# Attention, soft MoE and feed-forward in one program: a twelfth weight block, and token turnings by quarters of the columns

### What is the reference?

```python
# attention: batch 2, 8 heads, 768 positions, head_dim 64
mask = q_bucket[:, :, :, None] == k_bucket[:, :, None, :]
scores = np.where(mask, scale * np.matmul(q, k.transpose(0, 1, 3, 2)), -1000000000.0)
attn = softmax(scores)
x = np.matmul(attn, v).transpose(0, 2, 1, 3).reshape(1536, 512)

# soft MoE: 8 experts, 4 slots each, F = 1024
logits = x @ phi                                  # 1536 x 32
d = softmax over tokens of logits
slot_input = (d.T @ x).reshape(8, 4, 512)
for e in range(8):
    slot_out[e] = np.maximum(slot_input[e] @ w1[e], 0.0) @ w2[e]
c = softmax over slots of logits
x = c @ slot_out

# feed-forward, 512 -> 2048 -> 512
h = x @ w_in
out = (h * np.tanh(log1p(exp(h)))) @ w_out
```

### What does the change do?

It makes one more weight block, block 11, out of the last 16 KB of each partition of the tokens `x_nat`, free once the slot inputs are made. To have room, `xT` shrinks from all 512 columns to two buffers of 128 columns each; a group of turnings is now 512 tokens with 128 columns, and the logits are added up quarter by quarter between the turnings. `hid_t`, `so_part` and `c_hi` move to other places. At the tail of attention all of the last head's weighings now come ahead of the turning of the last head but one, and the first quarters' turnings come between and behind the last two heads' turnings. VectorE makes the selection tiles ahead of the last two norms instead of behind them. SyncE loads `w2_4` once the last weighing is done instead of after the logits, `w2_5` after the slot inputs instead of after the first expert pair's first layer, and the last four matrices after `hid_done` 1 and 2 instead of also waiting for `so_done` 1. GpSimd's cut of `w_out` waits for other layers, as the places of its outputs are exchanged.

```diff
--- before.py
+++ after.py
@@ -142,9 +142,9 @@
         assert top[0] <= ring_at
 
         blocks = [ring_at + 3 * BLOCK + n * BLOCK for n in range(5)] + [ring_at + n * BLOCK for n in range(3)]
-        blocks += [late_at, late_at + BLOCK, late_at + 2 * BLOCK]
-        W1_BLOCK, W1_NTH = (0, 2, 4, 5, 8, 9, 2, 1), (1, 1, 1, 1, 1, 1, 2, 2)
-        W2_BLOCK, W2_NTH = (1, 3, 6, 7, 10, 0, 3, 4), (1, 1, 1, 1, 1, 2, 2, 2)
+        blocks += [late_at, late_at + BLOCK, late_at + 2 * BLOCK, late_at - BLOCK]
+        W1_BLOCK, W1_NTH = (0, 2, 4, 5, 8, 9, 0, 2), (1, 1, 1, 1, 1, 1, 2, 2)
+        W2_BLOCK, W2_NTH = (1, 3, 6, 7, 10, 11, 4, 5), (1, 1, 1, 1, 1, 1, 2, 2)
 
         r_at = [ring_at]
         qn0 = sb("qn0", [P, T, 2, D], at=r_at)
@@ -167,17 +167,15 @@
         si_t = sb("si_t", [P, C, NS], at=s_at)
         so_t = sb("so_t", [P, C, NS], at=s_at)
         hid = [sb(f"hid{n}", [P, DM], at=s_at) for n in range(2)]
-        hid_t = [sb(f"hid_t{n}", [P, 4, 4, E // 2, SPE], at=s_at) for n in range(E // 2)]
-        so_part = sb("so_part", [P, DM], at=s_at)
-        c_hi = sb("c_hi", [P, TOK], F32R, at=s_at)
-        assert s_at[0] <= x_at[0] + 4 * 2 * B * T * HALF
+        so_part = sb("so_part", [P, DM], at=[x_at[0]])
+        assert s_at[0] <= blocks[11]
 
         w1_sb = [sb(f"w1_{e}", [P, C, F], at=[blocks[W1_BLOCK[e]]]) for e in range(E)]
         w2_sb = [sb(f"w2_{e}", [P, FC, DM], at=[blocks[W2_BLOCK[e]]]) for e in range(E)]
         w_in_sb = sb("w_in_sb", [P, C, F2], at=[blocks[6]])
 
-        xT = sb("xT", [P, C, TOK], at=[blocks[10]])
         c_at = [blocks[10] + BLOCK]
+        xT = sb("xT", [P, 2, TOK], at=[c_at[0]])
         c_pack = sb("c_pack", [P, TOK], F32R, at=c_at)
         cn4 = sb("cn4", [P, NT, 4 * NS], at=c_at)
         cs = sb("cs", [P, 3 * NT], at=c_at)
@@ -199,8 +197,14 @@
 
         dT = sb("dT", [P, LW], at=l_at)
         dn = sb("dn", [P, NT, NS], at=l_at)
+        h_at = [early_at]
+        hid_t = [sb(f"hid_t{n}", [P, 4, 4, E // 2, SPE], at=h_at) for n in range(E // 2)]
+        assert h_at[0] <= l_at[0]
+        h_at = [l_at[0]]
         cn = sb("cn", [P, NT, NS], at=l_at)
-        assert l_at[0] <= ring_at
+
+        c_hi = sb("c_hi", [P, 512], F32R, at=h_at)
+        assert max(l_at[0], h_at[0]) <= ring_at
 
         m_at = [blocks[10]]
         m_hi = sb("m_hi", [P, F2], F32R, at=m_at)
@@ -209,7 +213,7 @@
 
         wo_raw = [sb(f"wo_raw{n}", [P, NF // 2, DM], at=[blocks[8 + n]]) for n in range(2)]
         wo_lo = [sb(f"wo_lo{n}", [P, NF // 2, DM], F32R, at=[blocks[8 + n]]) for n in range(2)]
-        wo_hi = [sb(f"wo_hi{n}", [P, NF // 2, DM], F32R, at=[blocks[(5, 0)[n]]]) for n in range(2)]
+        wo_hi = [sb(f"wo_hi{n}", [P, NF // 2, DM], F32R, at=[blocks[(0, 5)[n]]]) for n in range(2)]
         UW = 2 * 512
         f_at = [blocks[1]]
         fe = [sb(f"fe{n}", [P, UW], at=f_at) for n in range(2)]
@@ -234,17 +238,17 @@
             "q_paired k_paired")
         qk_in, v_in = sems("qk_in0 qk_in1"), sems("v_in0 v_in1")
         block_in = sems("block_in0 block_in1 block_in2 block_in3 block_in4 block_in5 block_in6 block_in7 "
-                        "block_in8 block_in9 block_in10")
+                        "block_in8 block_in9 block_in10 block_in11")
         const_in, ops_in = sems("const_in0 const_in1 const_in2"), sems("ops_in0 ops_in1 ops_in2")
         (t_done, t_copied, hi_done, lo_done, hashed, bits_done, bits_scaled, keys_done, max_done, shifted, exp_done,
          p_turned, p_by_act, pv_done, o_copied, o_turned, den_done, rden_done, normed) = sems(
             "t_done t_copied hi_done lo_done hashed bits_done bits_scaled keys_done max_done shifted exp_done "
             "p_turned p_by_act pv_done o_copied o_turned den_done rden_done normed")
         w_in_in, wo_in = sems("w_in_in0 w_in_in1 w_in_in2 w_in_in3"), sems("wo_in0 wo_in1 wo_in2 wo_in3")
-        (x_transposed, xt_by_act, xt_by_dve, logits_done, d_max_done, d_exp_done, d_transposed, dn_done, l_copied,
+        (x_transposed, xt_by_act, xt_by_dve, chunk_done, logits_done, d_max_done, d_exp_done, d_transposed, dn_done, l_copied,
          l_transposed, max_turned, fit_sub_done, fit_exp_done, fit_done, d_part_done, d_sum_done, c_max_done, c_exp_done, c_norm_done, c_transposed, c_packed,
          si_done, si_copied, sit_done, sit_copied, banks_zero, ones_made, rep_made) = sems(
-            "x_transposed xt_by_act xt_by_dve logits_done d_max_done d_exp_done d_transposed dn_done l_copied "
+            "x_transposed xt_by_act xt_by_dve chunk_done logits_done d_max_done d_exp_done d_transposed dn_done l_copied "
             "l_transposed max_turned fit_sub_done fit_exp_done fit_done d_part_done d_sum_done c_max_done c_exp_done c_norm_done c_transposed c_packed si_done si_copied "
             "sit_done sit_copied banks_zero ones_made rep_made")
         (hid_clear, hid_done, relu_done, hidt_done, hidt_copied, so_done, so_copied, sot_done, sot_copied, parts_done, parts_copied, hw_done, mhi_copied,
@@ -309,6 +313,10 @@
         def x_cols(g):
 
             return x_nat[:, g // 4, :, D * (g % 4):D * (g % 4 + 1)]
+
+        def x_third(n):
+
+            return xT[:, n // 3 % 2, 512 * (n % 3):512 * (n % 3) + 512]
 
         NSB, NUN = TOK // 512, NF // 2
 
@@ -456,16 +464,16 @@
             load_w1(4)
             sp.wait_ge(pv_done, G - 1)
             load_w1(5)
-            sp.wait_ge(logits_done, 1)
+            sp.wait_ge(pv_done, G)
             load_w2(4)
+            sp.wait_ge(si_done, 1)
+            load_w2(5)
 
             sp.wait_ge(hid_done, 1)
-            load_w2(5)
             load_w1(6)
-            sp.wait_ge(so_done, 1)
             load_w1(7)
+            sp.wait_ge(hid_done, 2)
             load_w2(6)
-            sp.wait_ge(hid_done, 2)
             load_w2(7)
             sp.wait_ge(so_done, 2)
             for n in range(4):
@@ -551,8 +559,10 @@
             for ep in range(E // 2):
                 gp.memset(hid_t[ep][:, :, :, :, :], 0.0).then_inc(hid_clear, 1)
 
-            pool.wait_ge(so_done, 3)
+            pool.wait_ge(hid_done, E // 2)
             for n in range(4):
+                if n == 2:
+                    pool.wait_ge(so_done, E // 2)
                 pool.wait_ge(wo_in[n], 16)
                 f = slice(4 * (n % 2), 4 * (n % 2) + 4)
                 gp.tensor_scalar(wo_hi[n // 2][:, f, :], wo_raw[n // 2][:, f, :], 1.0, 0.0, ALU.mult, ALU.add
@@ -651,8 +661,9 @@
 
             for n in range(0, NT, 2):
                 act.wait_ge(x_transposed, n + 1)
-                sc.copy(xT[:, :, n * P:(n + 1) * P], banks[n % 4].rearrange("p (c t) -> p c t", c=C)
-                        ).then_inc(xt_by_act, 1)
+                if n // 3 >= 2:
+                    act.wait_ge(chunk_done, n // 3 - 1)
+                sc.copy(x_third(n), banks[n % 4]).then_inc(xt_by_act, 1)
             act.wait_ge(d_max_done, 1)
             sc.activation(dT[:, :], banks[4][:, 0:LW], ACT.Exp, bias=neg_max[:, :], accum_out=d_sum[:, :]
                           ).then_inc(d_exp_done, 1)
@@ -813,8 +824,6 @@
                     norm(piece[1])
                 if T * h + s + LEAD < T * G:
                     row_max(T * h + s + LEAD)
-            norm(G - 2)
-            norm(G - 1)
 
             link(ve.tensor_reduce(sel4[:, :], ident[:, :].rearrange("p (g s) -> p s g", g=4), AX.X, ALU.add))
             for ep in range(E // 2):
@@ -823,10 +832,19 @@
                                       ident[:, :].rearrange("p (e n s) -> p e s n", e=2, n=2)[:, :, rows, :],
                                       AX.X, ALU.add))
             ve.tensor_copy(sel_rep[:, :, :], sel4[:, :].unsqueeze(1).broadcast_to([P, 4, NS])).then_inc(rep_made, 1)
-            for n in range(1, NT, 2):
+
+            def copy_third(n):
+
                 dve.wait_ge(x_transposed, n + 1)
-                ve.tensor_copy(xT[:, :, n * P:(n + 1) * P], banks[n % 4].rearrange("p (c t) -> p c t", c=C)
-                               ).then_inc(xt_by_dve, 1)
+                if n // 3 >= 2:
+                    dve.wait_ge(chunk_done, n // 3 - 1)
+                ve.tensor_copy(x_third(n), banks[n % 4]).then_inc(xt_by_dve, 1)
+
+            norm(G - 2)
+            copy_third(1)
+            norm(G - 1)
+            for n in range(3, NT, 2):
+                copy_third(n)
 
             dve.wait_ge(xt_by_act, NT // 2)
             dve.wait_ge(xt_by_dve, NT // 2)
@@ -880,8 +898,8 @@
 
                     f = slice(512 * ep, 512 * ep + 512)
                     dve.wait_ge(c_transposed, ep + 1)
-                    link(ve.tensor_copy(c_hi[:, f], banks[7]))
-                    ve.scalar_tensor_tensor(out=c_pack[:, f], in0=c_hi[:, f].bitcast(F32), scalar=neg_lo_c[:, :],
+                    link(ve.tensor_copy(c_hi[:, :], banks[7]))
+                    ve.scalar_tensor_tensor(out=c_pack[:, f], in0=c_hi[:, :].bitcast(F32), scalar=neg_lo_c[:, :],
                                             in1=banks[7], op0=ALU.mult, op1=ALU.add).then_inc(c_packed, 1)
```

(49 more changed lines are left out.)

### What did one profiled run look like?

How to read it: one execution, slowest core, us unless ns; L and a number is a source line. 1 busy time by engine, 2 the same in 40 slices (tenths; PEclk the granted TensorE clock), 3 DMA queues, 4 the chain that set the end, 5 groups by cost and what they waited for, 6 DMA issues and landing times.

```text
span 504.4 us, 7297 instructions
## 1 busy us (share of the span) xinstructions
PE 451.3 (89%) x2631; PEld 306.6 (61%) x2631; DVE 306.8 (61%) x505; ACT 303.4 (60%) x462; POOL 128.5 (25%) x87
## 2 busy tenths in 40 slices
PE   4589999999999999999987979927988799989995
PEld 3466666676766667666653222306867588868884
DVE  5255565655556565566545311199999978896841
ACT  3377777787777778777831100337637847774750
POOL 2050404031030402100000000084424625554560
PEclk9699999999999999999999898877999999998999
DMA  9797956598478987686284399940000200020002
GB/s 197 158 189 156 197 130 148 115 366 174 107 160 220 318 169 241 130 259 236 73 334 167 143 406 386 385 182 1 0 0 1 83 0 1 0 80 3 0 0 83
DMA packets 50944, 75.66 MB, mean 150 GB/s; under 512 B 24833, under 2 KB 27777, under 8 KB 50817
## 3 DMA queue, kind: packets, MB, share of 16 engines
q1 hardware_dynamic: 50408, 73.85, 51.1%
q10 hardware_dynamic: 504, 1.39, 1.2%
HBM read 51.45 MB, written 3.15 MB: 108 GB/s over the span
## 4 chain that ended last, share of the span: by engine, by line
PE 71%; DVE 13%; DMA 6%; issue 4%; ACT 4%; ACTq 1%; DVEq 0%
PE unit L331 29%; PE o_acc L331 23%; PE unit L1040 14%; DMA w<-in_moe_w 4%; DVE g L925 3%; DVE fe L906 3%; DVE fu L914 2%; PE o_acc L1006 2%; ACT fr L703 1%; PE o_acc L1068 1%; DVE wo_lo L893 1%; PE unit L1111 1%; ACT fr L705 1%; DVE nmax L776 1%; DMA turned<-in_q 1%
## 5 line engine op out<-in xcount | busy, mean ns | idle before, releaser
L776 DVE TENSOR_REDUCE nmax<-unit 128x1 f32<-128x768 f32 x96 | 91.8, 956 | 89.9 <-PE unit L331 89.0
L603 ACT ACTIVATE probs<-unit,shift,keep 128x768 f32<-128x768 f32 x96 | 95.5, 995 | 52.6 <-DVE shift L779 52.6
L331 PE MATMUL unit<-op 128*128 128x512 f32 (+1 forms) x384 | 93.7, 367 | 4.3 <-DMA op<-bit 4.3
L568 POOL TENSOR_TENSOR g_lo<-g,g_hi 128x1024 fp32r<-128x1024 f32 x24 | 72.3, 3012 | 80.3 <-ACT g_hi L696 80.3
L1040 PEld LDWEIGHTS unit<-ident,probs 128*128 128x128 f32 x576 | 63.7, 142 | 38.2 <-ACT probs L603 22.6
L1040 PE MATMUL unit<-ident,probs 128*128 128x128 f32 x576 | 83.0, 281 | 4.4 <-ACT probs L603 4.1
L612 ACT COPY turned<-unit 128x768 f32<-128x768 f32 x96 | 76.5, 797 | 0.7 <-PE unit L1040 0.7
L331 PE MATMUL o_acc<-turned,vn 128*64 128x384 f32 x384 | 72.1, 498 | 0.0
L331 PEld LDWEIGHTS unit<-op 128*128 128x128 f32 x384 | 60.1, 195 | 13.9 <-issue 8.9
L925 DVE TENSOR_TENSOR g<-fv,fr 128x1024 f32<-128x1024 f32 x24 | 45.0, 1874 | 4.2 <-ACT fr L705 4.2
L518 POOL TENSOR_SCALAR cuts<-qk_t 128x768 fp32r<-128x768 f32 x14 | 11.7, 838 | 138.7 <-ACT qk_t L595 107.0
(11 more groups left out here) (139 smaller groups left out, 561.5 us busy)
## 6 DMA issues: line engine op xcount, KB each, us to landing
w<-in_moe_w SPq DMA_DIRECT2D x16, 2048.0 KB, 10.7
op<-cuts SPq DMA_DIRECT2D x31, 384.0 KB
op<-cuts SPq DMA_DIRECT2D x31, 192.0 KB
w_in_sb<-in_moe_w_in SPq DMA_DIRECT2D x4, 1024.0 KB, 14.7
wo_raw<-in_moe_w_out SPq DMA_DIRECT2D x4, 1024.0 KB, 14.5
vn<-in_v SPq DMA_DIRECT2D x8, 384.0 KB, 3.3
out_x<-stage SPq DMA_DIRECT2D x12, 256.0 KB, 2.3
qn<-in_q SPq DMA_DIRECT2D x14, 192.0 KB, 4.4
```

The lines of the kernel that those rows point to most:

```text
L331: return nc.tensor.matmul(out_, lhsT, rhs, start=start, stop=stop, skip_group_check=True)
L568: gp.tensor_tensor(g_lo[n % 2][:, :], g[n % 2][:, :], g_hi[n % 2][:, :].bitcast(F32), ALU.subtract).then_inc(g_lo_done, 1)
L603: sc.activation(probs[i % 3][:, :], unit("S", i)[:, 0:S], ACT.Exp, bias=shift[:, g % 4, t:t + 1], scale=keep[:, g % 4, t:t + 1], accum_out ...
L776: ve.tensor_reduce(nm, unit("S", i)[:, 0:S], AX.X, ALU.max, negate=True).then_inc(max_done, 1)
```

### How long did it take before?

| | before |
|---|---|
| time, median of 3 runs | 503.17 us (501.81 to 1118.07) |
| profiled execution: its time, its span | 506.48 us, 504.4 us |
| mean granted TensorE clock | 0.959 |
| PE busy | 451.3 us (89%) |
| DVE busy | 306.8 us (61%) |
| ACT busy | 303.4 us (60%) |
| POOL busy | 128.5 us (25%) |
| DMA moved | 75.66 MB, mean 150 GB/s |

### Did it help?

Change in run time: -1.5%.

The changed kernel takes 494.68 us (median of 4 runs, 494.61 to 495.95) against 502.49 us for the kernel before. The ratio is 0.9846, with a 95% interval of 0.9822 to 0.987. Measured again beside other runs of the kernel before it was 0.9817 (0.9781 to 0.9854). The change saves 7.8 us by the first pair of medians (7.1 if the one run of 1118.07 us is left out of the kernel before) and 8.6 us by the second, 494.69 against 503.32 us. The ratios and their intervals leave out executions more than 1.5% above the fastest of their kernel, here that one and a run of 507.44 us in one experiment.

What follows compares the result with a forecast made beforehand. One TensorE chain bounds the kernel up to the first expert layer, then TensorE's expert matmuls and weight transfers side by side; the smaller of their gains (8.0, 7.5) sets the end: 503.2 - 7.7 = 495.5 us, between 492.0 and 499.5.

Steps and rivals of the forecast that it cites:

- The tail: End of attention to the logits: TensorE starts 1.1 us earlier, works almost without a gap; gain about 2.1 us.
- The stream: Weight transfers behind the first expert layer: one 5.4 us block leaves, start 2.1 us earlier; end comes 7.5 us earlier.
- TensorE's waits: Expert layers: a 3.87 us wait, the longer layer behind it (5.15 against 3.62) and 0.52 us go; 8.0 with the 2.1.
- TensorE's layers and the transfers both lead into the feed-forward stage, which stays as it is: Behind the experts: VectorE paces an unchanged stage; the end moves by the smaller gain, 7.5 us or a little more.
- The named way to the other side: Expert layers: small idle pieces keep TensorE's clock low; seven layers cost 10.7 us more, kernel takes 506 us.

Runs made afterwards that it cites:

- one experiment: The changed kernel with only the load of `w2_5` made to wait again for the first expert pair's first layer: 501.51 us, ratio 0.9946.

### Why was the prediction right, and which term was mis-sized?

**The main cause.** The kernel became about 8 us faster, 494.7 us, for two reasons that add up. The larger one is the start of a stream of transfers. The last five expert matrices and the 8.4 MB of weights of the feed-forward stage come as one unbroken stream of about 49 us. TensorE waited for expert matrices in it (3.87 and 4.32 us ahead of the fourth first layer in two profiles of the kernel before, not at all in the changed one), and GpSimd, which cuts the output weights for the feed-forward stage, waits for its last part. The change issues the first load of this stream, `w2_5`, when the slot inputs are done, 6.3 us ahead of the end of the first expert pair's first layer, where it was issued before. With the new block and the early loads but the old tail of attention the kernel took 497.25 and, measured again, 498.6 us against 503.1 and 503.3 us (ratios 0.9847 and 0.9891). With the new block kept and only the load of `w2_5` made to wait for that first layer again, the kernel went back up to 501.5 us. The smaller reason is the tail of attention, repacked so that TensorE doesn't wait for copies: alone it gave 500.7 against 503.1 us (ratio 0.9962, interval 0.9926 to 0.9997).

**The tail, predicted 2.1 us.** Right: the maximum over the logits started at 269.16 before and 266.76 after, 2.4 us earlier, and everything behind it moved along. The forecast let TensorE's pieces follow each other almost without a gap, since three quarters of the columns need no last head, and so they do. One detail the forecast left open: the two memsets (L852) end 0.4 us behind the logits, and they, no longer the logits, now hold the maximum.

**The stream, predicted 7.5 us: the mis-sized term.** The forecast counted one block of 5.4 us taken out of five, plus the tail's 2.1 us. What moves the end of a stream that never pauses is its start. Transfers from 265 to 335 us in 40 slices of 1.75 us, before and after:

```profile
GB/s 0 0 0 269 337 390 202 9 0 0 0 149 366 396 394 415 410 403 412 405 401 386 385 390 386 385 390 385 382 389 382 383 386 391 384 386 390 385 379 116
```

```profile
GB/s 399 390 59 0 0 158 315 382 341 352 403 421 417 424 385 364 398 391 389 392 383 387 386 385 383 383 387 387 384 390 387 384 390 252 26 0 0 0 0 0
```

Before, the stream starts in slice 12 (284 to 286 us) and ends in slice 40. After, it starts in slice 6 (274 to 276 us) and ends in slices 34 and 35. It has 27 full slices both times and parts of slices at its ends, about 49 us, so nothing was taken out of it; it was moved as a whole by about 10 us. The issue of its first load says the same. SyncE's rows on the timeline, before and after:

```profile
283.44 0.37 SPq L428 DMA_DIRECT2D w<-in_moe_w  x1
```

```profile
273.01 0.37 SPq L436 DMA_DIRECT2D w<-in_moe_w  x1
...
279.34 0.92 SPq L432 DMA_DIRECT2D w<-in_moe_w  x2
```

The 10.4 us between 283.44 and 273.01 are the tail's 2.4, the 6.3 us from the slot inputs to the end of the first layer (273.01 to 279.34) and 1.7 us by which that layer was longer in the profiled execution of before. The distance from this first issue to GpSimd's first cut of the output weights, which waits for their transfer, hardly depends on the trigger: it was 44.4 to 44.7 us in the four profiles with the late trigger (two of the kernel before, one with only the tail of attention changed, one with only the load of `w2_5` put back) and 44.8 to 44.9 us in the four with the early one. So the block's part is 6.3 us less about 0.3 us, some 6.0 us, and not 5.4 us. The run in which only this load was put back lost 6.2 to 6.8 us by the medians; its single runs scatter by 5 us and more, so it agrees but can't tell 6.0 from 5.4 us by itself.

What the forecast left out is the start-up of the stream; the 6.0 us lie between the 5.4 us of one transfer and the 7.3 us of transfer and start-up together. Before, the load issued at 283.44 brought 149 GB/s in the slice from 284.25 to 286 us and full rate only behind it, so by an estimate from these slices its data began to flow about 1.9 us behind the issue. After, that start-up lies ahead of the end of the first layer: the next matrices are issued at 279.34 behind a transfer still under way (the 2.1 MB of `w2_5` take until about 280.7 us, by the sum of the slices). The Trainium skill (DMA: Bandwidth & Descriptors, Rules for kernel authors) advises to issue a transfer early and to wait on its semaphore late, since the fixed cost of its set-up then overlaps. This trace agrees: the start-up now passes while TensorE works on the slot inputs and the first layer.

**TensorE's waits, predicted 3.87, 1.53 and 0.52 us.** All three are gone: the fourth first layer starts without a wait and takes 3.62 us, the last layer waits for no transfer. The slow layer behind the wait (5.15 us in one profile of before, 6.42 in another, 6.09 in the run with the old loads, 4.93 with only the load of `w2_5` put back) came with the wait each time, with a mean granted clock of 0.55 to 0.73 over it, and was absent whenever the wait was.

**TensorE's layers and the transfers both lead into the feed-forward stage, which stays as it is.** Right. Timeline, the first matmuls of that stage and GpSimd's first cut of the output weights, before and after:

```profile
326.02 1.48 PE L331 MATMUL unit<-c_pack,m_pack 128*128 128x512 f32 x4
327.81 1.90 POOL L558 TENSOR_SCALAR wo_hi<-wo_raw 128x2048 fp32r<-128x2048 f32 x1 [51.29 <-DMA wo_raw<-in_moe_w_out]
```

```profile
316.13 1.50 PE L339 MATMUL unit<-c_pack,m_pack 128*128 128x512 f32 x4
317.84 1.90 POOL L568 TENSOR_SCALAR wo_hi<-wo_raw 128x2048 fp32r<-128x2048 f32 x1 [43.73 <-DMA wo_raw<-in_moe_w_out]
...
331.71 2.87 POOL L578 TENSOR_TENSOR g_lo<-g,g_hi 128x1024 fp32r<-128x1024 f32 x1 [2.23 <-ACT g_hi L707]
```

The matmuls start 9.9 us earlier and the cut 10.0 us earlier. The forecast let the later of the two set the end, and which one is later differs between executions. In this profile GpSimd is done with its four cuts and waits 2.23 us for the other engines. In the second profile of the changed kernel it goes from the cuts straight to the same step, so there the transfers come last:

```profile
317.73 11.74 POOL L568 TENSOR_SCALAR wo_hi<-wo_raw 128x2048 fp32r<-128x2048 f32 x4 [43.71 <-DMA wo_raw<-in_moe_w_out]
329.44 3.33 POOL L578 TENSOR_TENSOR g_lo<-g,g_hi 128x1024 fp32r<-128x1024 f32 x1
```

From there on the order of the work is the same. That stage was 1.8 us shorter in the profiled execution after, most likely by the clock and not by the change: see the last section.

**The sum.** 495.5 us was forecast and 494.7 measured. Between the first two profiles the way to the feed-forward stage became 9.9 us shorter where 7.7 was forecast. 1.7 of the 9.9 us are the slow clock in the first two expert layers of the profiled execution of before; the other 8.2 are the tail's 2.4 and 5.8 us of the block, near the 6.0 us above. By the medians the gain is 7.1 to 8.6 us. So the mechanism was right and both of its terms a little small.

**The named way to the other side.** The forecast named one, TensorE's clock staying low through seven expert layers. It did not happen: in the changed kernel they run at 3.62 us each, with a granted clock of 1.00 from the tail of attention to the end of the last layer (252.8 to 307.9 us).

### What carries over to other kernels?

When a stream of transfers runs without a hole and its end is on the path, look at what starts it and at the hole in front of it: memory for one more buffer was worth the distance between the two triggers here (6.3 us, less 0.3), not the length of one transfer (5.4 us). That holds as long as the early transfer is still under way when the others are issued; with a trigger still further ahead a new hole would open, and the gain would stop at one transfer and its start-up. No run shows this limit. Such a buffer helps only if its load is issued where the hole is; held to the old trigger, the same buffer was worth nothing that the times show (501.5 us, against 500.7 us without it). Memory can be had by making a large intermediate in pieces (here transposed tokens by quarters), and if the pieces also need different inputs, those that are ready early fill the waits of the ones that are late.

### What did the runs show of the hardware that was not expected?

TensorE's clock differs between executions of one and the same kernel, by stretches of some microseconds. The first two expert layers of the kernel before took 8.75 us in one profile, with a mean granted clock of 0.68 from 278.1 to 283.4 us (so in part at 1.2 and in part at 2.4 GHz), and 7.05 us in another. In the feed-forward stage the steps behind the copies to `stage` show it too. Timeline of VectorE, kernel after, then kernel before in its second profile:

```profile
390.89 0.68 DVE L924 TENSOR_SCALAR fe<-fe 128x1024 f32<-128x1024 f32 x1
398.37 0.69 DVE L924 TENSOR_SCALAR fe<-fe 128x1024 f32<-128x1024 f32 x1 [1.06 <-ACT fe L700]
```

```profile
398.94 0.68 DVE L906 TENSOR_SCALAR fe<-fe 128x1024 f32<-128x1024 f32 x1
408.00 0.69 DVE L906 TENSOR_SCALAR fe<-fe 128x1024 f32<-128x1024 f32 x1 [2.67 <-ACT fe L689]
```

From one step to the next pass 7.48 us in the one and 9.06 us in the other, for the same work. In the first profile of before the step took 9.10 us and TensorE's mean granted clock over it was 0.85; in the kernel after it was 1.00. The second such place took 9.03 us in one profile of the changed kernel and 7.43 us in the other, so it is not the change that decides it. That is 1.6 us at each place, differing from execution to execution of one kernel. Two or three such places would make up the width of the measured times (491.5 to 495.6 us for the changed kernel in its second measurement). The Trainium skill (TensorE: Matmul & The Clock Gate, What's actually happening) says that the number of matmuls that one kernel runs at the low clock, before the throttle is released, varies from run to run. These profiles agree in that the clock varies between runs of one kernel, and they show it in mid-kernel, by stretches of 1.6 to 1.7 us of lost time. Why the clock fell in a given stretch of a given execution stays open.

The medians depend on this as well. The two measurements of the kernel with the block and the old tail, 497.25 and 498.6 us, differ by nearly one such stretch, and the split of the 8 us between tail and block is known from the times only to about 2 us (the block's two ratios give 5.5 and 7.7 us).
